# GpSimd subtractions in 256-column pieces, VectorE operands in halves, and a new order of weight sets in an attention and feed-forward kernel

**Profile.** One profiled execution on the slowest core, in us unless ns is written; L12 is line 12 of the kernel. 1 busy time (PEld: TensorE's weight loads), 2 busy tenths in 40 slices (PEclk: granted clock), 3 DMA queues, 4 the chain that ended last, 5 costly groups with the idle time before them and its releaser, 6 DMA issues.

```text
span 967.4 us, 15201 instructions
## 1 busy us (share of the span) xinstructions
PE 934.2 (97%) x5512; PEld 887.1 (92%) x5512; DVE 716.8 (74%) x1281; ACT 486.6 (50%) x940; POOL 577.6 (60%) x482
## 2 busy tenths in 40 slices
PE   7989999998988999989999999999999999999998
PEld 5878888887777999989999999999999999999998
DVE  6898666868878888886888987766677665656555
ACT  4766344343424444334444346665767566665642
POOL 2443232243368877876777866676676866666651
PEclk9999999999999899999999999999999999999999
DMA  7632121211112222221222212122223222242211
GB/s 218 202 106 93 64 75 61 91 55 44 66 66 65 67 66 66 67 66 48 68 66 69 69 55 66 61 70 66 66 67 131 76 56 77 66 142 66 67 44 65
DMA packets 39497, 74.89 MB, mean 77 GB/s; under 512 B 4480, under 2 KB 6400, under 8 KB 39424
## 3 DMA queue, kind: packets, MB, share of 16 engines
q1 hardware_dynamic: 38992, 73.51, 24.3%
q10 hardware_dynamic: 432, 0.43, 0.2%
HBM read 69.20 MB, written 4.72 MB: 76 GB/s over the span
## 4 chain that ended last, share of the span: by engine, by line
PE 80%; DVE 12%; issue 3%; ACT 2%; DMA 1%; POOL 1%; SPq 1%; DVEq 0%; ACTq 0%; POOLq 0%
PE bank L659 71%; PE bank L574 3%; PE bank L598 3%; DVE w_lo L1239 2%; DVE acc L1234 1%; PE bank L586 1%; DVE hid L1259 1%; DVE hid L1224 1%; DVE x_lo L1166 1%; DVE acc L1176 1%; PE bank L571 1%; PE bank L609 1%; DMA k_sb<-kT 1%; DVE acc L1085 1%; DVE acc L1161 1%
## 5 line engine op out<-in xcount | busy, mean ns | idle before, releaser
L659 PE MATMUL bank<-x_hi,w_hi 128*128 128x384 f32 (+2 forms) x864 | 295.7, 342 | 6.6 <-DVE u_sb L1224 3.5
L659 PE MATMUL bank<-x_lo,w_hi 128*128 128x384 f32 (+2 forms) x864 | 291.5, 337 | 0.0
L659 PE MATMUL bank<-x_hi,w_lo 128*128 128x384 f32 (+2 forms) x864 | 291.0, 337 | 0.0
L659 PE MATMUL bank<-w_hi,w2o_hi 128*128 128x384 f32 x576 | 194.5, 338 | 4.7 <-DVE acc L1234 4.2
L659 PE MATMUL bank<-w_hi,w2o_lo 128*128 128x384 f32 x576 | 193.0, 335 | 0.0
L659 PE MATMUL bank<-w_lo,w2o_hi 128*128 128x384 f32 x576 | 192.9, 335 | 0.0
L452 POOL TENSOR_TENSOR w2o_lo<-raw_w,w2o_hi 128x512 fp32r<-128x512 f32 x72 | 101.8, 1436 | 143.9 <-ACT w2o_hi L883 143.9
L659 PEld LDWEIGHTS bank<-x_hi,w_hi 128*128 128x128 f32 x864 | 164.2, 190 | 17.8 <-issue 4.6
L659 PEld LDWEIGHTS bank<-x_hi,w_lo 128*128 128x128 f32 x864 | 164.0, 190 | 4.1
L659 PEld LDWEIGHTS bank<-x_lo,w_hi 128*128 128x128 f32 x864 | 164.2, 190 | 3.6
L1234 DVE TENSOR_TENSOR acc<-bank,acc 128x384 f32<-128x384 f32 x248 | 135.5, 553 | 41.7 <-PE bank L659 40.5
(11 more groups left out here) (86 smaller groups left out, 1503.1 us busy)
## 6 DMA issues: line engine op xcount, KB each, us to landing
raw_w<-weights SPq DMA_DIRECT2D x204, 256.0 KB, 2.7
q_sb<-qT SPq DMA_DIRECT2D x15, 288.0 KB, 3.3
k_sb<-kT SPq DMA_DIRECT2D x30, 144.0 KB, 3.5
v_sb<-v_local SPq DMA_DIRECT2D x8, 390.0 KB, 4.8
out<-acc SPq DMA_DIRECT2D x2, 1536.0 KB, 6.5
v_sb<-v_strided SPq DMA_DIRECT2D x8, 325.0 KB, 4.0
out<-acc SPq DMA_DIRECT2D x4, 384.0 KB, 2.4
mask_sb<-consts_bf ACTq DMA_DIRECT2D x1, 224.0 KB, 2.9
```

The source lines that it names most:

```text
L659: mm = nc.tensor.matmul(ps[:, 0:width], w[:, col:col + P], x, start=(first and p == 0), stop=(last and p == 2), skip_group_check=True)
```

**Old kernel.**

| | before |
|---|---|
| time, median of 3 runs | 967.52 us (965.91 to 968.81) |
| profiled execution: time, span | 969.18 us, 967.4 us |
| TensorE matmul busy | 934.2 us (97% of the span) |
| VectorE busy | 716.8 us (74%) |
| ScalarE busy | 486.6 us (50%) |
| GpSimd busy | 577.6 us (60%) |
| chain of waits, share by engine | PE 80%, DVE 12%, issue 3%, ACT 2% |
| mean granted TensorE clock | 0.989 |

**Reference program.**

```python
def _attn_ref(q, k, v):                      # 4 x 8 heads x 576 x 64
    scores = np.where(masks, scale * (q @ k.T), -1e9)
    attn = np.exp(scores - max) / (sum + 1e-9)
    return attn @ v
def _moe_ref(x, w_gate, w_val, w_out, rms_g):   # 512 -> 1536 -> 512
    xn = x / rms * rms_g
    g = xn @ w_gate
    silu = g * (1.0 / (1.0 + np.exp(-g)))
    return (silu * (xn @ w_val)) @ w_out
def _moe2_ref(x, w_in, w_out):                  # 512 -> 2048 -> 512
    r = np.maximum(x @ w_in, 0.0)
    return (r * r) @ w_out
```

**Modification.** GpSimd's subtractions for low parts are issued in pieces of 256 columns (its squares of 576 columns in two halves), with one semaphore increment after the last piece. VectorE's operand subtractions and token combinations (128 x 768) become two instructions of 128 x 384; in the rounds the second-half slots stand between accumulations, and the semaphores count by two. In the chunks, the seven operands move from chunks 12 to 18, one each, to even chunks 12 to 22. The first two weight sets are split at chunks 20 and 21 instead of 20 and 22, with ScalarE's copy of the sums one chunk later. In the first layer's rounds the loads, high parts and low parts of sets go ahead of those of the out pieces.

```diff
-SET_CHUNK = {20: 0, 22: 1}
-OPERAND_CHUNK = 12
+SET_CHUNK = {20: 0, 21: 1}
+OPERAND_CHUNK = {12: (B11,), 14: (B21, B22), 16: (T1,), 18: (T3,), 20: (T2,), 22: (T4,)}
+TOKEN_CHUNK = {14: T1, 16: T3, 18: T2, 20: T4}
+NARROW = 256
...
             load_set(0)
+            load_set(1)
             load_out(0)
-            load_set(1)
             for n in range(STEPS1):
                 load_set(2 * n + 2)
                 if n + 1 < STEPS1:
+                    load_set(2 * n + 3)
                     load_out(n + 1)
-                    load_set(2 * n + 3)
...
+            def low_parts(lo, raw, hi):
+
+                for first in range(0, lo.shape[1], NARROW):
+                    cols = slice(first, min(first + NARROW, lo.shape[1]))
+                    op = nc.gpsimd.tensor_tensor(lo[:, cols], raw[:, cols], hi[:, cols].bitcast(F32), ALU.subtract)
+                return op
+
             def low_piece(i, sent, hi, lo):
 
                 pool.wait_ge(w_hi_done[i], sent + 1)
-                nc.gpsimd.tensor_tensor(lo, raw_w[:, i, :], hi.bitcast(F32), ALU.subtract).then_inc(w_split[i], 1)
+                low_parts(lo, raw_w[:, i, :], hi).then_inc(w_split[i], 1)
...
                 pool.wait_ge(s_hi_done, m + 1)
-                nc.gpsimd.tensor_tensor(w2_lo[:, m % 2, 6 * P:], s_raw[:, :, :].rearrange("p s f -> p (s f)"),
-                                        w2_hi[:, m % 2, 6 * P:].bitcast(F32), ALU.subtract).then_inc(s_split, 1)
+                low_parts(w2_lo[:, m % 2, 6 * P:], s_raw[:, :, :].rearrange("p s f -> p (s f)"),
+                          w2_hi[:, m % 2, 6 * P:]).then_inc(s_split, 1)
...
             for n in range(STEPS1):
-                low_out(n)
                 low_in(2 * n + 2)
                 if n + 1 < STEPS1:
                     low_in(2 * n + 3)
+                low_out(n)
...
                 hidden_high(c, slot)
+                if c - 1 in SET_CHUNK:
+                    high_sums(SET_CHUNK[c - 1])
                 norm_step(batch - 1, s)
...
-                if 0 <= c - OPERAND_CHUNK < OPERANDS:
-                    high_operand(0, c - OPERAND_CHUNK)
+                for e in OPERAND_CHUNK.get(c, ()):
+                    high_operand(0, e)
                 if c in SET_CHUNK:
                     high_in(SET_CHUNK[c])
-                    high_sums(SET_CHUNK[c])
...
                 copy_first(m)
-                high_out(n)
...
                 if n + 1 < STEPS1:
                     high_in(m + 3)
                     high_sums(m + 3)
+                high_out(n)
...
-            def low_operand(r, e):
+            def low_operand(r, e, k):
                 dve.wait_ge(op_hi_done, OPERANDS * r + e + 1)
                 slot = SLOT[r][e]
-                nc.vector.tensor_tensor(slots_lo[:, slot, :, :], operand(r, e), slots_hi[:, slot, :, :].bitcast(F32),
+                nc.vector.tensor_tensor(slots_lo[:, slot, k, :], operand(r, e)[:, k, :], slots_hi[:, slot, k, :].bitcast(F32),
                                         ALU.subtract).then_inc(op_ready, 1)
...
-                e = c - OPERAND_CHUNK
-                if 0 <= e < OPERANDS:
-                    low_operand(0, e)
-                if 2 <= e < 6:
-                    combine_tokens(0, (T1, T3, T2, T4)[e - 2])
+                for e in OPERAND_CHUNK.get(c, ()):
+                    for k in range(2):
+                        low_operand(0, e, k)
+                if c in TOKEN_CHUNK:
+                    for k in range(2):
+                        combine_tokens(0, TOKEN_CHUNK[c], k)
...
-                    if i == 1 and begun_operands(n)[2]:
-                        next_operand(n, False)
+                    if i in (1, 2) and begun_operands(n)[2]:
+                        next_operand(n, False, i - 1)
                 for i in range(4):
                     if n:
                         add_bank(n - 1, 1, i)
-                    if i == 1 and not begun_operands(n)[2]:
-                        next_operand(n, False)
+                    if i < 2 and not begun_operands(n)[2]:
+                        next_operand(n, False, i)
```

More of the change, by code:

```diff
@@ L473, in low_in @@
                     hi, lo = (shaped(w[:, m % 2, part], raw) for w in (w2_hi, w2_lo))
-                    nc.gpsimd.tensor_tensor(lo, raw, hi.bitcast(F32), ALU.subtract).then_inc(w_split[i], 1)
+                    if len(raw.shape) == 3:
+                        op = nc.gpsimd.tensor_tensor(lo, raw, hi.bitcast(F32), ALU.subtract)
+                    else:
+                        op = low_parts(lo, raw, hi)
+                    op.then_inc(w_split[i], 1)
                 pool.wait_ge(s_hi_done, m + 1)
-                nc.gpsimd.tensor_tensor(w2_lo[:, m % 2, 6 * P:], s_raw[:, :, :].rearrange("p s f -> p (s f)"),
-                                        w2_hi[:, m % 2, 6 * P:].bitcast(F32), ALU.subtract).then_inc(s_split, 1)
+                low_parts(w2_lo[:, m % 2, 6 * P:], s_raw[:, :, :].rearrange("p s f -> p (s f)"),
+                          w2_hi[:, m % 2, 6 * P:]).then_inc(s_split, 1)
             def low_out(n):
@@ L491, in squares_of @@
                     pool.wait_ge(squares, done - 1)
-                x = acc[:, u, bass.ds(b * S, S)]
-                nc.gpsimd.tensor_tensor(sq[:, min(u, 1), :], x, x, ALU.mult).then_inc(squares, 1)
+                halves = (slice(0, S // 2), slice(S // 2, S))
+                for half in halves:
+                    x = acc[:, u, b * S + half.start:b * S + half.stop]
+                    op = nc.gpsimd.tensor_tensor(sq[:, min(u, 1), half], x, x, ALU.mult)
+                op.then_inc(squares, 1)
                 if u:
                     pool.wait_ge(squares, done)
-                    nc.gpsimd.tensor_tensor(sq[:, 0, :], sq[:, 0, :], sq[:, 1, :], ALU.add).then_inc(squares, 1)
+                    for half in halves:
+                        op = nc.gpsimd.tensor_tensor(sq[:, 0, half], sq[:, 0, half], sq[:, 1, half], ALU.add)
+                    op.then_inc(squares, 1)
             def low_of_batch(b):
@@ L749, in begin_set @@
                 if begins:
-                    pe.wait_ge(op_ready, OPERANDS * r + OPERANDS - 2)
+                    pe.wait_ge(op_ready, 2 * (OPERANDS * r + OPERANDS - 2))
                 if m > SETS1:
@@ L756, in begin_set @@
                 if begins:
-                    pe.wait_ge(op_ready, OPERANDS * r + OPERANDS - 1)
+                    pe.wait_ge(op_ready, 2 * (OPERANDS * r + OPERANDS - 1))
                 if m:
@@ L772, in end_set @@
                 if m == FIRST_SET[r]:
-                    pe.wait_ge(op_ready, OPERANDS * (r + 1))
+                    pe.wait_ge(op_ready, 2 * OPERANDS * (r + 1))
                 multiply(b, m, A22, r, T4, True, True)
@@ L925, in high_operand @@
                 if e in T_OPS:
-                    act.wait_ge(t_done, 4 * r + T_OPS[e])
+                    act.wait_ge(t_done, 2 * (4 * r + T_OPS[e]))
                 nc.scalar.activation(slots_hi[:, SLOT[r][e], :, :], operand(r, e),
@@ L1161, in add_tiles, with combine_tokens @@
                         nc.vector.tensor_tensor(a, ps, a, ALU.add).then_inc(out_added, 1)
-            def low_operand(r, e):
+            def low_operand(r, e, k):
                 dve.wait_ge(op_hi_done, OPERANDS * r + e + 1)
                 slot = SLOT[r][e]
-                nc.vector.tensor_tensor(slots_lo[:, slot, :, :], operand(r, e), slots_hi[:, slot, :, :].bitcast(F32),
+                nc.vector.tensor_tensor(slots_lo[:, slot, k, :], operand(r, e)[:, k, :], slots_hi[:, slot, k, :].bitcast(F32),
                                         ALU.subtract).then_inc(op_ready, 1)
-            def combine_tokens(r, e):
-                done = 4 * r + T_OPS[e] - 1
+            def combine_tokens(r, e, k):
+                done = 2 * (4 * r + T_OPS[e] - 1)
                 if done:
@@ L1174, in combine_tokens @@
                 left, right, kept = {T1: (T3, B11, B11), T3: (B22, T3, B22), T2: (B22, T1, B22), T4: (B21, T2, B21)}[e]
-                dve.wait_ge(op_ready, OPERANDS * r + kept + 1)
-                nc.vector.tensor_tensor(operand(r, e), operand(r, left), operand(r, right),
+                dve.wait_ge(op_ready, 2 * (OPERANDS * r + kept + 1))
+                nc.vector.tensor_tensor(operand(r, e)[:, k, :], operand(r, left)[:, k, :], operand(r, right)[:, k, :],
                                         ALU.subtract).then_inc(t_done, 1)
@@ L1264, in _, with next_operand @@
             last_ops = {0: (low_operand, B21), 1: (combine_tokens, T1), 2: (combine_tokens, T3), 3: (combine_tokens, T2)}
-            def next_operand(n, middle):
+            def next_operand(n, middle, k):
                 if ROUND_OF[n] + 1 < len(ROUNDS):
@@ L1269, in next_operand, with both_halves @@
                     if last:
-                        low_operand(r, T2 if middle else T4)
+                        low_operand(r, T2 if middle else T4, k)
                     elif part in (middle_ops if middle else last_ops):
```

(11 more changed lines are left out.)

**Forecast.** TensorE was taken to set the end over most of the run; of about 15 us lost to idling and clock in three stretches, half, 7.5, was expected back, nothing elsewhere, giving 960 us, range 953 to 969.

**Outcome.** The kernel now needs 3.4% more time.

The changed kernel took 1000.02 us (median; 999.09 to 1001.28) against 967.25 us for the kernel before beside it: ratio 1.034, 95% interval 1.032 to 1.036. It is 33 us slower.

The account below looks back on a forecast made before the run.

Parts of the forecast that it names:

- three idle stretches: TensorE idle 3.64 us in 225 to 250, 4.45 in 300 to 315, 3.21 in 415 to 440; with clock losses about 15.
- nothing from the rest of the run: Outside the three stretches where TensorE idles or its clock falls, the prediction expected no gain.
- The rival that was named: First layer's twelve steps: GpSimd or VectorE limits, weight split 0.5 us late each, none of 15 us recovered, about 973; slower 0.16.
- The added work: GpSimd's subtractions: four 256-column pieces take 3.2 us against 2628 ns whole, 0.6 us more a set; fits, but closely.
- a two-set step of GpSimd: First layer step with two sets: GpSimd gains about 2 us of work, with 4.8 us free in 25.
- The gain that the forecast hoped for: Half of the about 15 us lost in three TensorE stretches comes back: 7.5 us.
- a window that had been called full: 390 to 415 us: TensorE busy 24.55 of 25 us at full clock, taken as setting the end.
- The reason given for that gain: VectorE: operands spread over even chunks, halved between accumulations in rounds, and GpSimd's long subtractions cut, so VectorE meets shorter ones.

**Why the prediction was wrong.**

The forecast was 960 us, 0.66 likely to be faster; the change took 1000 us.

- **What failed: the sum held no term for the reordering of weight loads.** The forecast took its gain from three idle stretches and put "nothing from the rest of the run" beside it. It said nothing of the change's move of sets ahead of out pieces, and so put it at nothing without a reason. (A set is the input weights of a step's block product, its sums are made from them by GpSimd, and the out pieces are the output weights.) The load queue issues in order, and with the new order it reads: set 2n+3, out pieces n+1, set 2n+4. The load of out pieces n+1 must wait until GpSimd has subtracted out pieces n, now its last work of the step. Set 2n+4 waits behind it, though its buffer is free before: in the step that was followed, from 393.1 us, while its load was issued at 400.0. GpSimd then sits idle for 4.67 us until the transfer has landed, the sums come late, ScalarE waits 3.10 us for them ahead of the copy of the first product, and TensorE waits for that copy: 33.8 us over the run, against 0.2 before. The first layer's step went from 24.3 to 27.1 us, 30.2 us in eleven steps.
- **This is the main cause, and it was shown from both sides.** With only the load queue's order mended, so that set 2n+4 is issued ahead of out pieces n+1, the changed kernel took 959.67 us (968.03 for the kernel before beside it), and TensorE's wait for the copy fell to 5.3 us. With the new order alone in the kernel before (loads, GpSimd and ScalarE), the time was 996.85 us.
- **How much the blocked load costs depends on GpSimd's instructions, and this stays open in part.** With GpSimd's subtractions whole, mending the load order took the changed kernel from 990.76 us only to 981.72, and TensorE's wait for the copy was 6.7 us before the mending. The 14 us that were then left over the kernel before are not explained by the load; the steps that had become longer were those in which VectorE prepares operands in halves, but no run separates the halves from the new order there.
- **The clock took a share of the loss.** In 315 to 640 us TensorE idled 33 us against 6 before, and the mean granted clock there was 0.94 against 0.98; right after a wait of 2.67 us the granted clock was 0.51 for 3.4 us, and the matmuls started 0.32 us apart instead of 0.17.
- **The rival that was named had the right place and the wrong mechanism.** It said that GpSimd or VectorE would become the limit in the first layer's steps, with the weight split late by 0.5 us in each, for 973 us. The split was late, but by idling, not by work: in 390 to 415 us GpSimd was busy 19.76 of 25 us, before 20.21, and the loss was 2.7 us a step. Taking the pieces away in the changed kernel, with the halves kept, left 990.76 us of the 1000.02.
- **The added work was sized about right.** The forecast put four pieces at 3.2 us for the 2.63 us of the whole subtraction; they took 3.36. It put 2 us on a two-set step of GpSimd; with the old order in the rounds and the pieces kept, GpSimd's work grew from 208.5 to 236.2 us in eleven steps, 2.5 a step. GpSimd was then busy for 23.5 of 25 us from 390 to 415 us, and TensorE's waits for the copy of the first product from 315 to 570 us were down to one of 3.3 us. So the work fits, as was said.
- **The gain that the forecast hoped for exists, almost at its size, but mostly elsewhere.** With the old order put back in the rounds alone, pieces, halves and moved chunks gave 959.75 us against 966.88, 7.1 us where 7.5 was forecast. That the sizes agree is in part luck, since the places differ. A part of it was looked for in the chunks, where the stretch from 225 to 250 us idled 3.64 us before and 2.13 in that run; but 275 to 300 us idled more instead (3.45 against 1.43), and the first layer's rounds started only 0.7 us earlier. The rounds gave 8.4 us in eleven steps. In 415 to 440 us, one of the stretches that were named, the idle time fell from 3.21 to 2.05 us and the clock rose from 0.86 to 1.00, and the step across it took about 4 us less. The first two steps, which hold the stretch from 300 to 315 us, took 1.2 us more. The other eight, of which "nothing" was expected, took 5.6 us less: from 390 to 415 us, a window that had been called full, TensorE went from 24.55 us to 25.00, but from 139 matmuls to 145. A busy share of 98% hid short waits, since a matmul counts as busy for 0.33 us and the next can start 0.17 us after it.
- **The reason given for that gain is borne out for the longest of VectorE's groups: shorter GpSimd instructions shorten it.** Beside GpSimd's pieces, VectorE's low parts of the hidden values, which read two SBUF operands, took 638 ns in the rounds; before they took 1244. With mended loads, where only the pieces differ, they took 638 beside pieces and 1262 beside whole instructions. Its accumulation from a PSUM bank took 544 to 546 ns either way. The Trainium skill, "SBUF — State Buffer", section "SBUF: two separate sides", says that a VectorE instruction with two SBUF inputs and a GpSimd instruction that reads SBUF exclude each other for the whole instruction. The trace agrees in that the group with one SBUF input did not move; of those with two, one product went the other way, from 667 to 802 ns. In the kernel with mended loads, whole GpSimd instructions gave 981.72 us and pieces 959.67. What the pieces give in the kernel before, without halves and moved chunks, was not measured, so the 7.1 us are not divided among the three.

**What to carry to other kernels.**

When work is reordered on several engines, write down the order of a queue's loads next to the order in which their buffers come free: one load that waits for the end of a step holds back every load behind it, even one whose buffer has long been empty. Here one such place in a loop cost 2.7 us a step on average, and moving the free load ahead of the waiting one turned 33 us of loss into 8 of gain. The Trainium skill's "DMA: Bandwidth & Descriptors", in "Rules for kernel authors", advises to issue a transfer early and to wait for it late; the 4.67 us that GpSimd stood idle here are what a late issue costs.

**What was not expected of the hardware.**

Cutting a VectorE instruction in two can leave each half as long as the whole while GpSimd runs long instructions. With the new order, the blocked loads and whole GpSimd instructions, a token combination of 768 columns took 1165 ns uncut, and 1230 ns for each half of 384 columns in the kernel that has the halves and moved chunks; the kernel with the halves was 6 us the faster all the same. With mended loads a half took 1157 ns beside whole GpSimd instructions and 742 beside pieces. A wait of TensorE of 2.67 us was followed by 3.4 us at a granted clock of 0.51, with matmuls 0.32 us apart instead of 0.17.
